# Listing the slots of a routed mixture of experts with one-hot products and gathering its rows, in place of scattering them into a table

## The chip, the cores and the metric

The program runs on one core of a Trainium2 chip. Five engines work from their own instruction streams: TensorE (PE in the profile; its weight loads PEld), VectorE (DVE), ScalarE (ACT), GpSimd (POOL) and SyncE (SP, which only issues transfers here). Semaphores tie them together. The metric is the device time of one execution in microseconds; what is compared is the median of several runs. A change of under about 0.2% of it, 1.4 us, is not told from none.

## What is computed

A chunked attention over 4 batches, 8 heads and 768 positions gives x, 3072 tokens of 512 features. A soft mixture of 8 experts with 4 slots each follows, and then a routed one, each token going to the two experts with the largest noisy logit:

```python
def _moe_ref(x, phi, w1, w2):                       # soft mixture: 32 slots in all
    logits = x @ phi
    d = softmax over tokens of logits               # [N, 32]
    slot_input = (d.T @ x).reshape(E, S_per_e, D)
    for e in range(E):
        slot_out[e] = np.maximum(slot_input[e] @ w1[e], 0.0) @ w2[e]
    c = softmax over slots of logits
    return c @ slot_out                             # so x is c [N, 32] times 32 rows

def _moe2_ref(x, w_gate, w_noise, noise, w1, w2):   # N, D, E, F = 3072, 512, 8, 1024
    noisy_logits = x @ w_gate + np.log1p(np.exp(x @ w_noise)) * noise
    top2 = the two largest of the 8;  top2_w = their softmax
    for e in range(E):
        for k in range(2):
            mask = top2[:, k] == e
            h = np.maximum(x[mask] @ w1[e], 0.0)
            out[mask] += top2_w[mask, k, None] * (h @ w2[e])
```

## The kernel before, in words

**Rows in place of tokens.** The soft mixture's output is c (32 coefficients a token) times 32 slot outputs. So the routed mixture never forms x: TensorE multiplies the slot outputs by w1b of each expert (`first_layer(e)`, line 826, eight of them), which gives G, 32 rows of 1024 per expert, kept by ScalarE as 128 x 256. A token's hidden layer is its 32 coefficients times G of its expert. `crow` holds for every token and each of its two choices a row of 34 words: the coefficients (as pairs of 16-bit halves), the gate and the token's number.

**Exactness by halves.** The products of the tiles run in 16 bits. G and W2 are each scaled by a power of two and split in a high and a low half. For G: VectorE takes maxima (1414), TensorE turns them (842), VectorE sets the scale (ending at line 1423), ScalarE writes the high halves, VectorE the low ones, and SP copies them into `Gs` by 16 transfers from one part of SBUF to another (line 442), for which it waits for both halves. For W2: `peak` (1370), `step_of`, `high` and `rest` (1400) on VectorE.

**Routing.** VectorE ranks every choice within its expert and so finds its slot, `posi`: 55 tiles of 128 slots, each tile of one expert, with some slots empty. GpSimd sends each choice's row to its slot in `slot_table`, a table in DRAM, by 48 indirect scatters of 128 rows (line 564). Ahead of that the table was cleared with one row for "empty" (line 546: 55 x 128 rows of 136 bytes), right behind the zeros for the output and in the queue of GpSimd; SP issues the load of the noise (line 408) at the same time. SP loads the table back in two transfers (449) once all scatters have landed. After `posi` VectorE orders the experts by their count (`perm`, line 1344) and works out the expert of each tile (`te`, `real`, lines 1347 to 1357).

**Streams.** SP asks for weights in 2 MB pieces into 15 slots of SBUF, each when its slot is free: w1a and w2a of the soft mixture in turn, then the eight w1b, then the first two W2 in the order of `perm` (lines 426, 427). It then waits for the first W2, tells VectorE (`w2_raw`), copies G's halves, and loads the table. What SP issues is in the order of its code, so a wait holds up all that stands behind it. The other six W2 are loaded in quarters while the tiles run.

**Tiles.** 55 in the order of the experts. For tile i ScalarE lays out the coefficients (`place`), TensorE turns them (850), multiplies by G's halves (855, waiting ahead of the first tile for all 16 copies), ScalarE and VectorE make the two halves of the relu, TensorE multiplies by W2's halves (864), ScalarE scales by the gate, and GpSimd adds the 128 rows into the output by an indirect DMA (573), which waits for the add before. A ring of four buffers lies between scale and add.

The order of each engine's instructions is written out by hand in its own block; nothing reorders it. The lines around the last w1b and the first W2 on SP read:

```python
sp.wait_ge(perm_ready, 1)
for k in range(2):
    used_a(9 + k)
    load_w2(k)
sp.wait_ge(w2_loaded[0], 16)
sp.sem_inc(w2_raw, 1)

sp.wait_ge(ghi_ready, E)
sp.wait_ge(glo_ready, E)
```

## Time and profile before

| | |
|---|---|
| median of 3 runs | 692.52 us (692.32 to 693.2) |
| profiled execution | 688.65 us; its span, from the first to the last instruction, 686.9 |
| TensorE busy | 546.7 us, 80% of the span; mean granted clock 0.897 of full speed |
| VectorE | 340.2 us, 50% |
| ScalarE | 255.8 us, 37% |
| GpSimd | 233.9 us, 34% |
| moved | 112.67 MB, mean 164 GB/s |

The profile is of one execution, so its times stand against its own 688.65 us. Times within it count from the span's start. A busy share over the whole span is a mean over stages with different limits: TensorE's busy share is low between 250 and 350 us and at its top after that. So the views that count are the chain of work that ended last, and then the timelines of single engines and the transfers in the stretches where it runs. In a timeline "[1.84 <-DMA x]" says that the engine was idle for 1.84 us ahead of the instruction and that a DMA into x ended the wait. A transfer's "us to landing" goes from its issue to its last byte.

### The profile page before, as it was taken

The page shows a single profiled execution, that of the slowest core. Times are in us where ns is not written, and L with a number is a line of the kernel's source. Part 1 is how long each engine was busy: PE and PEld are TensorE (multiplying, and loading weights), DVE is VectorE, ACT ScalarE, POOL GpSimd, SP SyncE. Part 2 cuts the span into 40 slices and gives each one's busy share as a digit, 9 for nine tenths or more (in the row PEclk, how much of TensorE's full clock was granted, in tenths as well). Part 3 has the DMA queues.
Part 4 walks back from the last instruction along what each step waited for, and adds up shares of the span by engine and source line. Part 5 has one row for each costly group of instructions (what it writes and reads, how often), then busy time and mean ns, then how long its engine had stood idle before and what let it go on. Part 6 is the DMA issues. An engine that isn't in the chain of part 4 may idle for free.

```text
span 686.9 us, 15631 instructions
## 1 busy us (share of the span) xinstructions
PE 546.7 (80%) x5188; PEld 329.9 (48%) x5189; DVE 340.2 (50%) x575; ACT 255.8 (37%) x553; POOL 233.9 (34%) x191
## 2 busy tenths in 40 slices
PE   4788888885968866640049999999999999999992
PEld 3677777774725543310025544454545454544440
DVE  4466565663672216618216666666666666422220
ACT  2666566772311002100114444344444444444430
POOL 2465554445000000478713323332323232322221
PEclk9899898886989989775559999999999999999997
DMA  5699988732999999990544545455555553333332
GB/s 142 216 231 235 263 236 244 199 92 88 310 124 399 398 397 406 409 379 19 133 62 93 112 103 110 104 108 106 107 107 107 107 107 46 46 46 46 46 47 31
DMA packets 103142, 112.67 MB, mean 164 GB/s; under 512 B 40160, under 2 KB 69648, under 8 KB 103104
## 3 DMA queue, kind: packets, MB, share of 16 engines
q1 hardware_dynamic: 91664, 89.28, 41.2%
q0 software_dynamic: 11440, 22.87, 21.3%
q8 instruction: 25, 0.41, 0.3%
q14 instruction: 13, 0.11, 0.0%
HBM read 87.27 MB, written 22.76 MB: 160 GB/s over the span
## 4 chain that ended last, share of the span: by engine, by line
PE 71%; POOL 8%; issue 7%; DVE 4%; DMA 4%; ACT 3%; SPq 0%; ACTq 0%; POOLq 0%; DVEq 0%
PE ps L864 42%; POOL slot_table L564 7%; PE ps L624 4%; PE ps L855 4%; PE ps L620 4%; PE ps L608 3%; PE ps L651 3%; DMA arena<-in_moe_w_dram 3%; PE ps L688 2%; PE ps L794 2%; PE ps L765 2%; PE ps L637 1%; PE ps L734 1%; PE ps L699 1%; ACT arena L953 1%
## 5 line engine op out<-in xcount | busy, mean ns | idle before, releaser
L864 PE MATMUL ps<-arena 128*128 x1320 | 299.8, 381 | 4.0 <-issue 3.3
L864 PEld LDWEIGHTS ps<-arena 128*128 128x128 f16 x1320 | 125.9, 98 | 143.1 <-issue 10.5
L1435 DVE SCALAR_TENSOR_TENSOR arena<-ps,arena 128x1024 f16<-128x1024 f32 x55 | 67.3, 1224 | 166.0 <-ACT arena L1041 166.0
L1041 ACT ACTIVATE arena<-ps 128x512 f16<-128x512 f32 x110 | 59.7, 595 | 137.0 <-PE ps L855 137.0
L573 POOL DMA_INDIRECT out_dram<-arena x27 | 48.8, 1807 | 107.8 <-ACT arena L1053 68.2
L564 POOL DMA_INDIRECT slot_table<-arena,zeros x48 | 50.7, 1057 | 29.8 <-DVE zeros L1333 15.5
L573 POOL DMA_INDIRECT out_dram<-logits,arena x14 | 26.2, 1870 | 70.6 <-ACT logits L1053 51.8
L1370 DVE TENSOR_REDUCE stat<-arena 128x1 f32<-128x2048 f32 x16 | 36.3, 2276 | 18.8 <-SPq L436 18.8
L620 PE MATMUL ps<-arena 128*128 128x16 f32 (+1 forms) x192 | 26.4, 277 | 22.3 <-issue 16.8
L573 POOL DMA_INDIRECT out_dram<-comb,arena x14 | 23.6, 1682 | 53.1 <-DMA out_dram<-logits,arena 28.4
L620 PEld LDWEIGHTS ps<-arena 128*128 128x128 f32 x192 | 25.1, 209 | 26.4 <-issue 26.4
L498 POOL COPY arena<-small 8x1536 f32<-8x1536 f32 x16 | 23.3, 1457 | 42.1 <-ACT arena L960 22.6
L1400 DVE SCALAR_TENSOR_TENSOR arena<-arena,stat 128x2048 f16<-128x2048 f32 x16 | 37.4, 2342 | 0.0
L855 PEld LDWEIGHTS ps<-small,arena 128*128 x440 | 29.5, 98 | 13.9 <-issue 0.9
L1050 ACT ACTIVATE small<-arena,stat 128x1 f32 (+1 forms) x55 | 16.2, 294 | 52.1 <-PE ps L864 43.1
L855 PE MATMUL ps<-small,arena 128*128 128x128 f16 x440 | 34.2, 220 | 0.7 <-ACT small L1033 0.7
L936 ACT COPY arena<-ps 64x512 f32<-64x512 f32 (+1 forms) x64 | 32.4, 506 | 2.2 <-PE ps L608 1.4
L651 PE MATMUL ps<-arena 128*32 128x128 f32 x768 | 25.6, 283 | 9.6 <-POOL arena L503 6.2
L921 ACT COPY arena<-ps 128x512 f32<-128x512 f32 (+1 forms) x32 | 14.6, 516 | 47.6 <-PE ps L608 47.6
L850 PE MATMUL ps<-ident,small 128*128 128x128 f16 x55 | 12.2, 221 | 25.1 <-ACT small L1027 24.7
L826 PE MATMUL ps<-arena,soT 128*32 128x256 f32 x256 | 23.1, 525 | 10.8 <-DMA arena<-in_moe_w_dram 10.8
L551 POOL IOTA small<- 128x8 int32 x1 | 0.1, 134 | 91.3 <-DVE soT L1241 91.3
(222 smaller groups left out, 732.8 us busy)
## 6 DMA issues: line engine op xcount, KB each, us to landing
arena<-in_moe_w_dram SPq DMA_DIRECT2D x20, 2048.0 KB, 22.2
arena<-in_moe_w_dram SPq DMA_DIRECT2D x12, 1024.0 KB, 5.5
arena<-in_moe_w_dram SPq DMA_DIRECT2D x24, 512.0 KB, 3.2
out_dram<-zeros POOLq DMA_DIRECT2D x2, 3200.0 KB, 19.4
arena<-in_q_dram SPq DMA_DIRECT2D x16, 384.0 KB, 3.6
arena<-in_k_dram SPq DMA_DIRECT2D x16, 384.0 KB, 4.3
arena<-in_v_dram SPq DMA_DIRECT2D x32, 176.0 KB
arena<-arena SPq DMA_DIRECT2D x16, 128.0 KB, 3.0
```

The lines of the kernel that those rows point to most:

```text
L564: pool.indirect_dma_start(out=table, out_offset=bass.IndirectOffsetOnAxis(ap=posi[:, kk, t:t + 1], axis=0), in_=crow[:, t, kk, :], in_offs ...
L573: pool.indirect_dma_start(out=out, out_offset=bass.IndirectOffsetOnAxis(ap=tab[:, i, ROW - 1:ROW].bitcast(I32), axis=0), in_=ysb[i % RING] ...
L620: mm(psS[:, t // 3, t % 3, :, 0:NM], qT[:, t * P:(t + 1) * P], mkB[:, :, bass.ds(g * NM, NM)], start=True, stop=True)
L624: last = mm(psS[j * Q:(j + 1) * Q, t // 3, t % 3, :, NM:KEYS], qT[:, c * CHUNK:(c + 1) * CHUNK], kB[:, :, c * CHUNK:c * CHUNK + WIN], star ...
L651: last = mm(psO[j * Q:(j + 1) * Q, t // 3, t % 3, :, :], aT[:, c * CHUNK:(c + 1) * CHUNK], vB[i][:, c // 2 + (1 - c % 2) * EV, :], start=T ...
L855: last = mm(psH[par][:, c // 4, (c % 4) * P:(c % 4 + 1) * P], Gs[:, bass.ds(expert, 1), c * P:(c + 1) * P].rearrange("p o n -> p (o n)"), ...
L864: last = mm(psY[par], hT[par][:, ph, c, :], W2[:, bass.ds(expert, 1), pw, c, :].rearrange("p o n -> p (o n)"), start=(c == 0 and ph == 0 a ...
L936: last = nc.scalar.copy(kB[own, h, LEFT + first:LEFT + first + tiles * P].rearrange("c (u p s) -> c u s p", p=P, s=2), psT[x][own, 0:tiles ...
L1041: nc.scalar.activation(hT[par][:, 0, 4 * n:4 * n + 4, :].rearrange("p c n -> p (c n)"), psH[par][:, n, :], ACT.Relu).then_inc(relu_act, 1)
L1370: V.tensor_reduce(wmax[:, n:n + 1], raw2[k][:, n * HALF:(n + 1) * HALF], AX, ALU.max, apply_absolute_value=True).then_inc(w2_peak, 1)
L1400: last = V.scalar_tensor_tensor(out=lo, in0=raw2[k][:, n * HALF:(n + 1) * HALF], scalar=sclW, in1=hi, op0=ALU.mult, op1=ALU.subtract)
L1435: V.scalar_tensor_tensor(out=hT[i % 2][:, 1].rearrange("p c n -> p (c n)"), in0=psH[i % 2].rearrange("p a n -> p (a n)"), scalar=0.0, in1= ...
```

## The change

**No table, but a list.** The rows of all choices are stored in order of token into `slot_rows` by one transfer (GpSimd, waiting for the gates), with 128 rows for "empty" behind them, stored where the table was cleared. Which choice is in which slot is found by products of one-hots. VectorE splits each slot number into tile (its upper bits) and column (its lower 7), writes them as 16-bit numbers, each twice side by side, and compares them with `iota16`, two numbers at a time: `in_tile`, 48 x 56 per partition, and `in_col`, 48 x 128 in four pieces. `marks` holds in_tile times the partition's number (ScalarE) and in_tile times the entry's number (VectorE). For each of the 48 entries TensorE multiplies in_col, turned, by marks, 128 x 112, and adds all up in one bank of PSUM: column by tile, the partition and the entry of whichever choice is there. `listing` runs these in four pieces of 12, two behind first layer 5 and two behind first layer 6. Five VectorE operations make of that the number of the row for each slot (`slot_row`), and GpSimd gathers each tile's rows with an indirect DMA, each waiting for the one before: eight ahead of the adds, then one behind each add. `place` waits for the gather of its tile. Constants are written by GpSimd.

**SP.** W2 of the first expert is asked for, when the order of the experts is known, ahead of the last three w1b. The second one waits for the list, in whose pieces it lands (slot 2).

**G's halves.** `Gs` has another layout, such that each copy moves 32 whole rows of 4 KB. SP copies the eight high halves and does not wait for the low ones, ScalarE issues the eight low ones. VectorE writes the low halves ahead of a register load (`scale_back(0)`) that stood ahead of them.

The diff, cut to its core:

```diff
 # SP
-            for k in range(2):
-                used_a(9 + k)
-                load_w2(k)
+            used_a(9)
+            load_w2(0)
+            for e in range(E - 3, E):
+                load_b(e)
             sp.wait_ge(w2_loaded[0], 16)
             sp.sem_inc(w2_raw, 1)
+            sp.wait_ge(listed, 1)
+            used_a(10)
+            load_w2(1)
             sp.wait_ge(ghi_ready, E)
-            sp.wait_ge(glo_ready, E)
-            for r in range(4):
+            for r in (0, 2):
                 for j in range(4):
-                    sp.dma_start(Gs[r * Q:(r + 1) * Q, :, j * FQ:(j + 1) * FQ],
-                                 G16[j * Q:(j + 1) * Q, r % 2, :, :]).then_inc(gs_loaded, 16)
+                    sp.dma_start(Gs[r * Q:(r + 1) * Q, j].rearrange("p e n -> p (e n)"),
+                                 G16[j * Q:(j + 1) * Q, 0].rearrange("p e n -> p (e n)")).then_inc(gs_loaded, 16)
...
 # GpSimd
-            pool.dma_start(table.rearrange("(i p) c -> p i c", p=P),
-                           trow[:, :].unsqueeze(1).to_broadcast([P, TILES, ROW])).then_inc(table_cleared, 16)
+            pool.dma_start(slot_rows[2 * N:2 * N + P], trow[:, :]).then_inc(spare_stored, 16)
...
-            for kk in range(2):
-                pool.wait_ge(rows_ready, kk + 1)
-                for t in range(NT):
-                    pool.indirect_dma_start(
-                        out=table, out_offset=bass.IndirectOffsetOnAxis(ap=posi[:, kk, t:t + 1], axis=0),
-                        in_=crow[:, t, kk, :], in_offset=None).then_inc(rows_scattered, 16)
+            pool.wait_ge(gates_placed, 1)
+            pool.dma_start(slot_rows[0:2 * N].rearrange("(p r) c -> p (r c)", p=P),
+                           crow.rearrange("p t k c -> p (t k c)")).then_inc(rows_stored, 16)
+            def gather(i):
+                if i:
+                    pool.wait_ge(gathered, i * 16)
+                pool.indirect_dma_start(
+                    out=tab[:, i, :], out_offset=None, in_=slot_rows,
+                    in_offset=bass.IndirectOffsetOnAxis(ap=slot_row[:, i:i + 1], axis=0)).then_inc(gathered, 16)
...
             for i in range(TILES):
                 add(i)
+                if i + AHEAD < TILES:
+                    gather(i + AHEAD)
 # TensorE
+                for j in range(n * PER, (n + 1) * PER):
+                    last = mm(ps[:, 2, 0:2 * IDS], in_col[:, j, :], marks[:, j].rearrange("p a i -> p (a i)"),
+                              start=(j == 0), stop=(j == ENT - 1))
...
+            for e in range(2, 6):
                 first_layer(e)
+            listing(0)
+            listing(1)
+            first_layer(6)
+            listing(2)
+            listing(3)
+            first_layer(7)
 # ScalarE
+            nc.scalar.activation(marks[:, :, 0], in_tile, ACT.Copy, scale=pid[:, 0:1]).then_inc(part_marked, 1)
...
+            act.wait_ge(glo_ready, E)
+            for r in (1, 3):
+                for j in range(4):
+                    act.dma_start(Gs[r * Q:(r + 1) * Q, j].rearrange("p e n -> p (e n)"),
+                                  G16[j * Q:(j + 1) * Q, 1].rearrange("p e n -> p (e n)")).then_inc(gs_loaded, 16)
 # VectorE
+            V.tensor_tensor(in_tile.rearrange("p j (i s) -> p j i s", s=2), twos(tile16, IDS), ids(ENT, IDS),
+                            ALU.is_equal).then_inc(in_tile_ready, 1)
...
+            for n in range(LP):
+                own = slice(n * PER, (n + 1) * PER)
+                V.tensor_tensor(in_col[:, own].rearrange("p j (c s) -> p j c s", s=2), twos(col16[:, own], P),
+                                ids(PER, P), ALU.is_equal).then_inc(in_col_ready, 1)
...
             V.tensor_copy(perm, rank).then_inc(perm_ready, 1)
+            dve.wait_ge(listed, 1)
+            V.tensor_scalar(empty, ps[:, 2, 0:IDS], 0.0, pid[:, 1:2], ALU.is_equal, ALU.mult)
+            link(V.tensor_scalar(row_f, ps[:, 2, 0:IDS], float(ENT), -float(ENT), ALU.mult, ALU.add))
...
+            V.tensor_copy(slot_row, row_f).then_inc(slot_row_ready, 1)
```

How the change moves instructions shows at three places. A row is one instruction (x3: three alike), with its line, operation, what it writes and reads, and the semaphores it waits for.

On SP, between the last w1b and G's copies, before (`arena` is SBUF; `in_moe2_w1_dram` is w1b, `in_moe2_w2_dram` W2; TENSOR_LOAD reads an expert's number from `perm`):

```order
L396 DMA arena<-in_moe2_w1_dram 128x4x1024 [waits down_done]
L396 DMA arena<-in_moe2_w1_dram 128x4x1024 [waits up_done]
L396 DMA arena<-in_moe2_w1_dram 128x4x1024 [waits g_done]
L426 TENSOR_LOAD zeros [waits down_done,perm_ready]
L426 ISA x2
L427 ISA
L427 DMA arena<-in_moe2_w2_dram 128x8x512
L426 TENSOR_LOAD zeros [waits up_done]
L426 ISA x2
L427 ISA
L427 DMA arena<-in_moe2_w2_dram 128x8x512
L442 DMA arena<-arena 32x8x256 [waits w2_loaded0,glo_ready,ghi_ready]
```

and after:

```order
L450 TENSOR_LOAD zeros [waits down_done,perm_ready]
L450 ISA x2
L451 ISA
L451 DMA arena<-in_moe2_w2_dram 128x8x512
L420 DMA arena<-in_moe2_w1_dram 128x4x1024 [waits down_done]
L420 DMA arena<-in_moe2_w1_dram 128x4x1024 [waits up_done]
L420 DMA arena<-in_moe2_w1_dram 128x4x1024 [waits g_done]
L450 TENSOR_LOAD zeros [waits w2_loaded0,up_done,listed]
L450 ISA x2
L451 ISA
L451 DMA arena<-in_moe2_w2_dram 128x8x512
L471 DMA arena<-arena 32x2048 [waits ghi_ready]
```

The first W2, with the wait for the order of the experts, has moved ahead of three w1b, and the second one now waits for the first W2's landing and for the list.

On VectorE, from the last slot number to the tile table, before (`logits` and `small` hold routing scratch, `zeros` the integers: posi, perm):

```order
L1333 CAST zeros<-small 128x24 [waits chain]
L1338 TENSOR_REDUCE small<-small 128x8 [waits rows_ready]
L1339 TENSOR_TENSOR small<-small 128x64 [waits chain]
L1341 TENSOR_SCALAR small<-small 128x8 [waits chain]
L1342 TENSOR_TENSOR small<-small 128x64 [waits chain]
L1343 TENSOR_REDUCE small<-small 128x8 [waits chain]
L1344 CAST zeros<-small 128x8 [waits chain]
L1347 TENSOR_TENSOR small<-small 128x8
```

and after:

```order
L1413 CAST small<-small 128x96
L1421 TENSOR_TENSOR arena<-small,iota16 128x2688 [waits chain]
L1424 TENSOR_TENSOR arena<-arena,entry16 128x48x56 [waits in_tile_ready]
L1429 TENSOR_TENSOR arena<-small,iota16 128x1536 x4
L1433 TENSOR_REDUCE small<-small 128x8
L1434 TENSOR_TENSOR small<-small 128x64 [waits chain]
L1436 TENSOR_SCALAR small<-small 128x8 [waits chain]
L1437 TENSOR_TENSOR small<-small 128x64 [waits chain]
L1438 TENSOR_REDUCE small<-small 128x8 [waits chain]
L1439 CAST zeros<-small 128x8 [waits chain]
L1442 TENSOR_SCALAR small<-ps,pid 128x56 [waits listed]
```

The one-hots stand between the slots and the order of the experts (1344 before, 1439 after), and a wait for the list between that order and the tile table.

On TensorE, from first layer 5 to the turn of G's maxima, before (`soT` are the slot outputs, `ps` is PSUM):

```order
L826 MATMUL ps<-arena,soT 32x256 [waits g_ready,wB_loaded5]
L826 MATMUL ps<-arena,soT 32x256 x15
L826 MATMUL ps<-arena,soT 32x256 [waits g_ready,wB_loaded6]
L826 MATMUL ps<-arena,soT 32x256 x15
L826 MATMUL ps<-arena,soT 32x256 [waits g_ready,wB_loaded7]
L826 MATMUL ps<-arena,soT 32x256 x15
L842 MATMUL ps<-ident,small 8x128 [waits gmax_ready]
```

and after, from behind first layer 5 to first layer 7:

```order
L889 MATMUL ps<-arena 128x112 [waits in_col_ready,part_marked,entry_marked]
L889 MATMUL ps<-arena 128x112 x11
L889 MATMUL ps<-arena 128x112 [waits in_col_ready]
L889 MATMUL ps<-arena 128x112 x11
L870 MATMUL ps<-arena,soT 32x256 [waits g_ready,wB_loaded6]
L870 MATMUL ps<-arena,soT 32x256 x15
L889 MATMUL ps<-arena 128x112 [waits in_col_ready]
L889 MATMUL ps<-arena 128x112 x11
L889 MATMUL ps<-arena 128x112 [waits in_col_ready]
L889 MATMUL ps<-arena 128x112 x11
L870 MATMUL ps<-arena,soT 32x256 [waits g_ready,wB_loaded7]
L870 MATMUL ps<-arena,soT 32x256 x15
```

Of the 48 products of the list, 24 stand behind first layer 5 and 24 behind first layer 6, each of which waits for its w1b.

## Rows read from the trace of the kernel before

**Rows 1.** The chain that ended last, in order of time: start us, us, what.

```profile
281.74 1.06 POOL slot_table L564
...
345.86 2.18 DMA slot_table<-arena,zeros
...
350.68 0.28 PE ps L850
...
354.30 5.15 PE ps L864 x16
```

**Rows 2.** SP's timeline of 235 to 350, then L442's issues to landing.

```profile
284.51 13.70 SPq L427 DMA_DIRECT2D arena<-in_moe_w_dram  x2
...
331.33 10.89 SPq L442 DMA_DIRECT2D arena<-arena  x16
...
DMA to landing us min/median/max: 2.6/3.0/3.2
```

**Rows 3.** VectorE's timeline: start us, us, engine, line, op, out<-in, shapes, count.

```profile
268.98 0.36 DVE L1287 TENSOR_TENSOR logits<-logits,small 128x192 f32<-128x192 f32 x1
...
283.32 0.17 DVE L1344 CAST zeros<-small 128x8 int32<-128x8 f32 x1
...
283.60 0.62 DVE L1349 TENSOR_TENSOR comb<-small 128x448 f32<-128x448 f32 x1
...
287.87 0.41 DVE L1357 CAST zeros<-small 128x56 int32<-128x56 f32 x1
...
307.04 4.48 DVE L1370 TENSOR_REDUCE stat<-arena 128x1 f32<-128x2048 f32 x2 [18.76 <-SPq L436]
...
321.63 2.70 DVE L1414 TENSOR_REDUCE small<-arena 128x1 f32<-128x256 f32 x8
...
326.62 0.20 DVE L1423 RECIPROCAL stat<-stat 128x8 f32<-128x8 f32 x1
```

**Rows 4.** Busy time by stretch: us, engines' busy time, clock, DMA share, GB/s.

```profile
187.00:204.00 17.00, 11.01 (x75) 4.68 (x71) 13.20 (x22) 2.64 (x5) 0.00 (x0) 0.80 1.12 101
...
212.00:239.00 27.00, 24.98 (x532) 16.27 (x530) 6.52 (x21) 1.01 (x2) 0.00 (x0) 1.00 1.04 398
```

**Rows 5.** All DMA issues: out<-in, queue, count, KB each, median us to landing.

```profile
arena<-in_moe_w_dram SPq DMA_DIRECT2D x24, 512.0 KB, 3.2
...
slot_table<-trow POOLq DMA_DIRECT2D x1, 935.0 KB, 36.3
...
arena<-in_moe_noise_dram SPq DMA_DIRECT2D x1, 96.0 KB, 38.1
```

**Rows 6.** TensorE's timeline: start us, us, line, op, shapes, [idle before <- releaser].

```profile
199.21 7.62 PE L734 MATMUL ps<-arena 128*32 128x512 f32 x48 [1.20 <-ACT arena L1000]
...
234.08 0.44 PE L782 MATMUL ps<-ident,small 128*128 128x128 f32 x2
...
238.46 0.44 PE L782 MATMUL ps<-ident,small 128*128 128x128 f32 x2
...
258.75 1.95 PE L794 MATMUL ps<-arena,small 128*32 128x128 f32 x64 [0.59 <-DMA arena<-in_moe_w_dram]
...
285.82 3.55 PE L826 MATMUL ps<-arena,soT 128*32 128x256 f32 x32 [2.40 <-DMA arena<-in_moe_w_dram]
...
301.59 1.94 PE L826 MATMUL ps<-arena,soT 128*32 128x256 f32 x32 [1.84 <-DMA arena<-in_moe_w_dram]
...
351.68 1.23 PE L855 MATMUL ps<-small,arena 128*128 128x128 f16 x8 [0.74 <-ACT small L1033]
```

**Rows 7.** DMA packets, MB, share of 16 engines: 165 to 190, then 195 to 200.

```profile
q0 software_dynamic: 1710, 6.88, 92.0%
...
q1 hardware_dynamic: 1252, 0.04, 2.8%
...
q1 hardware_dynamic: 888, 0.05, 67.4%
```

**Rows 8.** The same of 332 to 344, the hardware queue.

```profile
q1 hardware_dynamic: 4352, 2.10, 72.5%
```

**Rows 9.** L573, the adds into the output, issue to landing.

```profile
DMA to landing us min/median/max: 4.4/4.8/5.6
```

More of the change, by code:

```diff
@@ L156, in attention_moe_moe @@
         sclG = stat[:, E:2 * E]
-        posi = zeros[:, 0:2 * NT].bitcast(I32).rearrange("p (k t) -> p k t", k=2)
+        ENT = 2 * NT
+        LP = 4
+        PER = ENT // LP
+        IDS = 56
+        posi = zeros[:, 0:ENT].bitcast(I32)
+        slot_row = zeros[:, 184:184 + IDS].bitcast(I32)
+        posf = small[:, 448:448 + ENT]
+        tile_i, col_i = [small[:, 496 + ENT * i:496 + ENT * (i + 1)].bitcast(I32) for i in range(2)]
+        tile16, col16 = [small[:, ENT * i:ENT * (i + 1)].bitcast(F16).rearrange("p (j s) -> p j s", s=2)
+                         for i in range(2)]
+        empty = small[:, 96:96 + IDS]
+        row_f = small[:, 160:160 + IDS]
+        in_col = at(0, 0, ENT * P // 2).bitcast(F16).rearrange("p (j c) -> p j c", c=P)
+        in_tile = at(2, 0, ENT * IDS // 2).bitcast(F16).rearrange("p (j i) -> p j i", i=IDS)
+        marks = at(2, ENT * IDS // 2, ENT * IDS).bitcast(F16).rearrange("p (j a i) -> p j a i", a=2, i=IDS)
         te, real = [zeros[:, 64 + 56 * i:120 + 56 * i].bitcast(I32) for i in range(2)]
@@ L285, in attention_moe_moe @@
         ranks_done = sem("ranks_done")
-        rows_ready = sem("rows_ready")
+        gates_placed = sem("gates_placed")
+        rows_stored = sem("rows_stored")
+        in_tile_ready = sem("in_tile_ready")
+        entry_marked = sem("entry_marked")
+        part_marked = sem("part_marked")
+        in_col_ready = sem("in_col_ready")
+        listed = sem("listed")
+        slot_row_ready = sem("slot_row_ready")
+        gathered = sem("gathered")
         te_ready = sem("te_ready")
         perm_ready = sem("perm_ready")
-        rows_scattered = sem("rows_scattered")
-        table_loaded = sem("table_loaded")
-        table_rest = sem("table_rest")
         g_done = sem("g_done")
@@ L416, in _, with load_b @@
                 load_a(n)
-            for e in range(E):
+            def load_b(e):
                 if e < 7:
@@ L575, in add @@
                     in_=ysb[i % RING], in_offset=None, compute_op=ALU.add).then_inc(added, 16)
+            AHEAD = 8
+            pool.wait_ge(spare_stored, 16)
+            pool.wait_ge(rows_stored, 16)
+            pool.wait_ge(slot_row_ready, 1)
+            for i in range(AHEAD):
+                gather(i)
             pool.wait_ge(out_zeroed, 32)
-            pool.wait_ge(table_loaded, 16)
-            pool.wait_ge(table_rest, 16)
             for i in range(TILES):
                 add(i)
+                if i + AHEAD < TILES:
+                    gather(i + AHEAD)
             pool.wait_ge(added, 16 * TILES)
@@ L837, in _, with listing @@
             mm(ps[:, 6, E:2 * E], allone[:, :], rt, start=True, stop=True).then_inc(ranks_done, 1)
-            for e in range(2, E):
-                first_layer(e)
+            def listing(n):
+                if n == 0:
+                    pe.wait_ge(entry_marked, 1)
+                    pe.wait_ge(part_marked, 1)
+                pe.wait_ge(in_col_ready, n + 1)
+                for j in range(n * PER, (n + 1) * PER):
+                    last = mm(ps[:, 2, 0:2 * IDS], in_col[:, j, :], marks[:, j].rearrange("p a i -> p (a i)"),
+                              start=(j == 0), stop=(j == ENT - 1))
+                if n == LP - 1:
+                    last.then_inc(listed, 1)
+            for e in range(2, 6):
+                first_layer(e)
+            listing(0)
[4 more added lines that the diff above has]
+            first_layer(7)
             pe.wait_ge(gmax_ready, 1)
@@ L1016, in _, with keep_g @@
             nc.scalar.activation(pair[:, 2, :], pair[:, 1, :], ACT.Exp).then_inc(gap_exp, 1)
-            for e in range(E):
+            def keep_g(e):
                 act.wait_ge(g_done, e + 1)
                 nc.scalar.copy(G[:, e, :], ps[:, 4 + e % 2, 0:FQ]).then_inc(g_ready, 1)
+            for e in range(3):
+                keep_g(e)
+            act.wait_ge(in_tile_ready, 1)
+            act.wait_ge(list_const, 4)
+            nc.scalar.activation(marks[:, :, 0], in_tile, ACT.Copy, scale=pid[:, 0:1]).then_inc(part_marked, 1)
+            for e in range(3, E):
+                keep_g(e)
             def place(i, par, early=False):
@@ L1344, in _ @@
             V.tensor_copy(perm, rank).then_inc(perm_ready, 1)
+            dve.wait_ge(listed, 1)
+            V.tensor_scalar(empty, ps[:, 2, 0:IDS], 0.0, pid[:, 1:2], ALU.is_equal, ALU.mult)
+            link(V.tensor_scalar(row_f, ps[:, 2, 0:IDS], float(ENT), -float(ENT), ALU.mult, ALU.add))
+            link(V.tensor_tensor(row_f, row_f, ps[:, 2, IDS:2 * IDS], ALU.add))
+            link(V.tensor_tensor(row_f, row_f, empty, ALU.add))
+            V.tensor_copy(slot_row, row_f).then_inc(slot_row_ready, 1)
             link(V.tensor_tensor(end, begin, cnt, ALU.add))
@@ L1430, in _ @@
                                        ).then_inc(glo_ready, 1)
+            scale_back(0)
             def low(i):
```

58 lines of the change are left out of this document (40 added, 18 removed).

## The prediction

> **What bounds the kernel now.** I read the chain of work that ended last first, then the stretches ahead of its longest piece. The program falls into attention (to about 165 us), the first mixture of experts (to 262), routing and G (to 354) and the tiles of the second mixture, in which TensorE hardly idles; the change can win only ahead of the first tile, at 354.30 [rows 1]. There the chain runs over GpSimd's 48 scatters, from 281.74 to the last landing at 348.04, and then over the load of the table. A second chain ends almost as late. The first W2 lands at 307.04, VectorE halves it (14.6 us to 321.63), takes G's maxima and sets its scale (5.2, to 326.82), and SP copies G's halves in 16 transfers [rows 2, 3]. These start 0.68 apart from 331.33 and land 2.6 to 3.2 after, so the last landed near 344.3. TensorE could have gone on there. It did so at 350.68, 3.62 ahead of 354.30 [rows 1]. Taking the scatters away is therefore worth 6.3 us, if nothing else on the second chain moves.
>
> The second chain hangs on the weight stream: pieces of 2 MB at 398 GB/s [rows 4], 5.25 us each, in the order asked for, so what delays the stream early delays W2. And it is delayed early. From 187 to 204 the DMA engines are all busy and move 101 GB/s [rows 4]. This is the clear of the slot table: 935 KB, issued at 167.9 behind the zeros for the output, landed 36.3 us later, on the software queue. It shares the engines with the load of the noise (96 KB in 3072 packets of 32 bytes), landed after 38.1 us, near 206 [rows 5], and the weights queue behind the noise. The first mixture then waits for weights: its last product starts at 258.75, when its weights land [rows 6].
>
> **The table clear goes.** 935 KB become 17. By 190 the software queue had moved 6.88 of its 7.5 MB, which is all of the zeros and a third of the clear, and noise had 1820 packets left. In 195 to 200, with the clear still on two thirds of the engines, 888 of them passed [rows 7]: the rest takes 10 us at most, 3.4 if the free third did it all. The weights then start between 192 and 199 instead of about 204. The third piece also waits for the first slot sums (a third of 7.62 us from 199.21, so 201.7 [rows 6]), lands at 209 to 217, and the last, seven pieces on, at 246 to 253. TensorE's own pace gives the other limit: one expert takes 4.38 when nothing is late (234.08 to 238.46), so the last product comes two experts on, at 247.2, and 0.8 for what stands ahead of it: 248.0 [rows 6]. I allow one more for unevenness and take 249.0: **9.7 us earlier**; bounds 10.7 and 5.2. What follows, up to the ranks, is a chain of small VectorE operations that moves as a whole.
>
> **Listing on VectorE delays W2's request.** SP asks for the first W2 when the order of the experts is known (283.49). The listing now stands ahead of that. Two casts go (0.4), five small operations come (0.9), and six one-hots: two of 2688 elements, four of 1536. No row has an operation with two 16-bit inputs. The nearest have two 32-bit inputs, one of them a word that is read again and again, as here: 192 elements 0.36, 448 elements 0.62 [rows 3], so 1.02 ns an element and 0.16 fixed (about half of it hidden where nothing is waited for). By elements the 11520 cost 11.7 + 0.8 = 12.5 us; by bytes, half the slope, 5.85 + 0.8 = 6.6. I take bytes: each step reads the same 4-byte words, with two numbers in each, both of them wanted. So the order is known 7.1 later in its chain (13.0 at the other end): 283.5 - 9.7 + 7.1 = **280.9**. For this price there is a page, the Trainium skill, VectorE: DVE Perf Modes, section "The perf-mode tier table": two-input operations run at two elements a cycle on 16-bit data in SBUF and at one on 32-bit; by it the six take the lower price, and no row here shows it.
>
> **The queue runs dry, and W2 goes first.** The fifth w1b landed at 285.8 [rows 6] and now comes at 272 to 276; the store of the rows, 0.84 MB, is some 2.1 us of that stretch. SP holds the last three w1b behind its wait for the order, so the DMA engines idle. W2's request follows 1.0 after the order (283.49 to 284.51 [rows 2]); 2 MB from an empty queue take 1.9 + 5.25 (512 KB land in 3.2 [rows 5], 1.3 of it moving). W2 lands at +8.15 from the order, the sixth w1b at **+13.4**, the seventh at +18.7.
>
> **The listing on TensorE stands behind those.** Its order is first layer 5, 24 products, first layer 6, 24 products. The same first layer took 3.55 at 285.82 and 1.94 at 301.59, and eight products of 128 columns took 1.23 after an idle stretch [rows 6]. At the slow rate: 13.4 + 3.55 + 3.7 = 20.7, then 3.55 + 3.7, listed at +27.9. At the fast one the seventh w1b sets it: 18.7 + 1.94 + 1.85 = +22.5. I take **+25**, about the middle, since both rates stand in this stretch: listed at **305.9**. VectorE waits for that with everything else queued behind: five operations of 56 elements (1.0), the tile table (4.9, to 288.28), the halving (14.6), G's maxima and scale (5.2) [rows 3]. The halving stands ahead of G's scale in the kernel before too; now it starts at 305.9 + 5.9 = 311.8 instead of 307.04, with W2 long there. Scale at **331.6**.
>
> **G's copies.** VectorE's low halves end 3.75 after the scale (331.24 - 326.82 = 4.42 before; a register load of 1.0 now stands behind them, and ScalarE's 0.41 a piece becomes the pace). SP's eight transfers start at +3.35, ScalarE's eight at +3.8. At 0.68 apart and 2.8 to land, the last is there at 3.8 + 4.7 + 2.8 = **+11.3**, where 16 on one queue took 17.5 [rows 2, 3]. If a transfer of 32 whole rows issues faster than one of 256 pieces, in 0.45, +9.8. So 342.9, and 3.62 on, the first tile: **346.5**.
>
> **What is hidden.** The eight gathers ahead wait for each other: from 306.9 on, some 3.5 us each (a scatter's pitch of 1.3 and 2.2 to land [rows 1]), the two that ScalarE needs first are there by 314 and all by 335, under G's copies to 342.9. If that cover went, they would set the first tile, at 339. ScalarE's product of 2688 elements, some 3 us, lies beside a TensorE that waits for weights. In the tiles GpSimd puts a gather of 1.3 between two adds (rival 4).
>
> **The sum.** 354.30 to 346.5 is -7.8 us; the tiles keep their length. Profiled, 688.65 - 7.8 = 680.9. The median of the three runs is 3.9 above the profiled run, so 692.52 - 7.8 = **684.7 us**.
>
> **Rivals.**
> (1) *The one-hots cost by elements.* 5.9 later: 690.6 us. For it: no row shows 16-bit pairs. Against: the bytes.
> (2) *The split of G's copies saves nothing.* From 332 to 344 the transfers kept the DMA engines 72.5% busy [rows 8], so these and not SP may set the pace. The last then lands 13 us after the first start, at +16.4: 689.8. Against: 2.10 MB went there in 4352 packets, 480 bytes each, 175 GB/s, and larger ones go at 398. The Trainium skill, DMA: Bandwidth & Descriptors, section "Issuing engines are not separate DMA queues", has several issuing engines share the 16 DMA engines and save only issue time; where the engines are the limit, that rule gives this rival's time.
> (3) *The clear did not hold up the weights.* If the small noise packets did so by themselves, nothing is given back early; the first tile comes at 346.5 + 9.7 = 356.2 and the run takes 694.4: **slower** by 1.9. It decides from an early shift of under 1.9 us on. Against: the 888 packets in 5 us beside the clear.
> (4) *The gathers hold up the adds.* An add lands 4.4 to 5.6 after its start [rows 9], and the next waits for that; a tile takes some 5.8. If the gather's 1.3 comes on top, adds come every 6.9 and the ring of four is used up after some ten tiles: 45 x 1.1 = 50 us, about 734, **slower**. Against: an add's issue is 1.8 of its 4.8, so the gather fits into the wait.
>
> **How the numbers follow.** Forecast 684.7: 0.68. Rival 1: 0.12; 2: 0.08; 3: 0.07; 4: 0.05. The forecast's own bounds (early shift -1.0 to +4.5, listing -2.5 to +2.9, copies -1.5) don't all fall on one side: 680.5 to 689. The range reaches on to rivals 1 and 2: **680 to 691**. About 0.2%, 1.4 us, is what a measurement can tell from nothing. Forecast and rivals 1 and 2 are faster, but for 0.05 of late ends: faster 0.83; same 0.06, with a little of rival 3; slower 0.11, the rest of 3 and 4.
>
> **What would show it.** In the trace after: 300 GB/s and more from 193 on, where it was 101; the first mixture's last product at 248 to 250 with no DMA ahead of it; one-hots of 1.56 and about 0.9 us; an idle DMA stretch between the fifth w1b and W2; VectorE idle some 25 us until the list; the first tile at 344 to 349, released by G's copies and not by a gather; tiles as long as before. I am wrong if the first tile starts after 352, or if the tiles lengthen.

## The result: 692.42 us before, 682.84 us after

Timed beside the kernel before, the changed one takes **682.84 us** (median of 4 runs, 681.69 to 683.1; before 692.42, 691.13 to 693.2): a ratio of 0.986, interval 0.9842 to 0.9879. The forecast was 684.7, in a range of 680 to 691. The profiled execution of after took 682.82 with a span of 681.1.

In the chain of work that ended last (start us, us, what), GpSimd's scatters [rows 1] have gone. It now runs over W2's request, the stream of weights, the list's products, VectorE's halving and G's copies:

```profile
280.46 0.49 SPq L450
...
281.90 14.87 DMA arena<-in_moe_w_dram
296.81 3.64 PE ps L870 x32
300.45 1.80 PE ps L889 x24
302.25 1.86 PE ps L870 x32
304.11 1.30 PE ps L889 x24
305.44 0.28 DVE small L1442
...
311.12 4.40 DVE stat L1471 x2
...
340.66 5.22 DMA arena<-arena
345.97 0.28 PE ps L912
...
349.56 5.16 PE ps L926 x16
```

TensorE's timeline (start us, us, line, op, shapes, [idle before <- releaser]) shows the two long waits of this stretch, and ahead of them the first mixture's last product, which started at 258.75 before [rows 6]:

```profile
248.29 1.95 PE L838 MATMUL ps<-arena,small 128*32 128x128 f32 x64 [0.29 <-DMA arena<-in_moe_w_dram]
...
296.81 3.64 PE L870 MATMUL ps<-arena,soT 128*32 128x256 f32 x32 [21.11 <-DMA arena<-in_moe_w_dram]
300.38 1.87 PE L889 MATMUL ps<-arena 128*128 128x112 f16 x24
302.18 1.93 PE L870 MATMUL ps<-arena,soT 128*32 128x256 f32 x32
304.05 1.35 PE L889 MATMUL ps<-arena 128*128 128x112 f16 x24
306.96 1.93 PE L870 MATMUL ps<-arena,soT 128*32 128x256 f32 x32 [1.56 <-DMA arena<-in_moe_w_dram]
...
345.97 0.26 PE L912 MATMUL ps<-ident,small 128*128 128x128 f16 x1 [16.22 <-DMA arena<-arena]
```

VectorE's timeline has the one-hots (the prediction's 1.56 and about 0.9 each), the order of the experts (L1439; 283.32 before [rows 3]) and the wait for the list:

```profile
272.49 1.56 DVE L1421 TENSOR_TENSOR arena<-small,iota 128x2688 f16<-128x2688 f16 x1
274.08 1.56 DVE L1424 TENSOR_TENSOR arena<-arena,entry 128x2688 f16<-128x2688 f16 x1
275.56 3.56 DVE L1429 TENSOR_TENSOR arena<-small,iota 128x1536 f16<-128x1536 f16 x4
...
280.26 0.17 DVE L1439 CAST zeros<-small 128x8 int32<-128x8 f32 x1
305.44 0.28 DVE L1442 TENSOR_SCALAR small<-ps,pid 128x56 f32<-128x56 f32 x1 [25.01 <-PE ps L889]
```

The busy time by stretch and the issue of the noise answer to [rows 4] and [rows 5]: 260 GB/s where 101 went, and the noise landed after 21.9 us instead of 38.1, at 189.3.

```profile
187.00:204.00 17.00, 11.02 (x76) 4.33 (x78) 13.19 (x21) 2.42 (x4) 0.00 (x0) 0.80 0.77 260
```

```profile
arena<-in_moe_noise_dram SPq DMA_DIRECT2D x1, 96.0 KB, 21.9
```

### The profile page after: what moved, and what is told of

It reads as the page before. It is cut to its first block, busy times and chain, and to the rows that moved or that the text cites. A ratio compares the mean times of both kernels' runs of the same rounds, so it can differ in the third digit from the quotient of the medians.

```text
span 681.1 us, 15773 instructions
## 1 busy us (share of the span) xinstructions
PE 543.2 (80%) x5236; PEld 330.0 (48%) x5237; DVE 347.0 (51%) x589; ACT 258.4 (38%) x554; POOL 242.0 (36%) x203
## 4 chain that ended last, share of the span: by engine, by line
PE 68%; DVE 10%; DMA 8%; issue 5%; ACT 4%; POOL 1%; ACTq 1%; SPq 1%; DVEq 0%; POOLq 0%
PE ps L926 40%; DMA arena<-in_moe_w_dram 5%; PE ps L668 4%; PE ps L917 4%; PE ps L664 3%; PE ps L652 3%; PE ps L695 3%; PE ps L732 2%; PE ps L838 1%; PE ps L809 1%; PE ps L778 1%; ACT arena L1015 1%; PE ps L743 1%; ACTq L1133 1%; PE ps L681 1%
## 5 line engine op out<-in xcount | busy, mean ns | idle before, releaser
L602 POOL DMA_INDIRECT arena<-slot_rows,zeros x55 | 57.8, 1050 | 66.0 <-DVE zeros L1446 36.2
L664 PE MATMUL ps<-arena 128*128 128x16 f32 (+1 forms) x192 | 25.2, 270 | 21.9 <-issue 16.5
L870 PE MATMUL ps<-arena,soT 128*32 128x256 f32 x256 | 19.6, 463 | 24.3 <-DMA arena<-in_moe_w_dram 24.3
L668 PE MATMUL ps<-arena 128*32 128x112 f32 x768 | 31.0, 330 | 0.0
```

Source lines behind the costliest of these rows:

```text
L602: pool.indirect_dma_start(out=tab[:, i, :], out_offset=None, in_=slot_rows, in_offset=bass.IndirectOffsetOnAxis(ap=slot_row[:, i:i + 1], a ...
L664: mm(psS[:, t // 3, t % 3, :, 0:NM], qT[:, t * P:(t + 1) * P], mkB[:, :, bass.ds(g * NM, NM)], start=True, stop=True)
L668: last = mm(psS[j * Q:(j + 1) * Q, t // 3, t % 3, :, NM:KEYS], qT[:, c * CHUNK:(c + 1) * CHUNK], kB[:, :, c * CHUNK:c * CHUNK + WIN], star ...
```

## A measure that scatters less: time from attention's end

Single executions of the kernel before differ by as much as the change is worth: 19 of them, timed beside the first experiments, took 685.84 to 695.69 (median 691.24). So the traces had to be made comparable. Three further traces of before and one of after, both unchanged, did that.

> The kernel before once more, for a second trace of it. The profiled execution of before took 688.65 us, its timed runs 692.3 to 693.2; the changed kernel's profiled execution and its runs agree (682.82 and 682.84). If the 3.9 us are a scatter of single executions of the kernel before, this trace gives 691 to 693.5 and shows where they lie: either in the stretch of the table clear and the noise (187 to 206 us), which my theory takes for the changeable part, or (rival) in the tiles, whose adds collide with weights. If the profile itself shortens a run, it gives 688 to 689 again.

> The kernel before, a third trace. In the two so far attention ends (first zeros issued) at 164.84 and 158.72 us, and the span ends 522.06 and 522.62 behind that. Theory: single executions differ by attention's length alone, so the span minus attention's end is 521.5 to 523.5 here too, whatever the time. Rival: the tail differs as well (by 2 us or more).

> The kernel before, a fourth trace; the same as for the third: tail of 521.5 to 523.5 us behind attention's end by the theory, and an end of attention anywhere from 158 to 172.

> The changed kernel once more, for a second trace. Its first one ended attention at 164.26 and its span 516.82 behind that. Theory: the tail is 516 to 518 again. If attention ends near 164 again, as in all seven variants of the changed kernel traced so far (161.8 to 165.0), some 3 us of the measured difference between the kernels lie ahead of anything that the change touches.

They took 683.09, 688.25, 681.95 and, after, 681.95 us. The first fits neither value that was expected of it, and neither place that was named for the scatter, the stretch of the clear or the tiles: in these traces nearly all of it lies in attention. Attention ends where GpSimd issues the zeros for the output, here in the first traces of before and after:

```profile
164.84 3.09 POOL L543 DMA_DIRECT2D out_dram<-zeros  x2
164.26 3.08 POOL L567 DMA_DIRECT2D out_dram<-zeros  x2
```

In the four traces of before that is at 164.84, 158.72, 164.21 and 156.53 us, and the span ends 522.06, 522.62, 522.29 and 523.67 behind it. (The fourth trace lies just outside what was expected of it: a tail of up to 523.5, an end of attention from 158 on.) The length of attention goes with the clock that TensorE was granted in it, which is a mean of its two levels, 1.2 and 2.4 GHz, as a share of the upper one. These are busy times of the stretch 0 to 155, of before, its fourth trace and after (columns as in [rows 4]; the clock is the first number behind the five engines):

```profile
0.00:155.00 155.00, 121.31 (x1910) 107.56 (x1911) 91.58 (x166) 96.20 (x173) 74.09 (x79) 0.88 0.76 206
```

```profile
0.00:155.00 155.00, 114.64 (x1969) 100.66 (x1970) 99.09 (x177) 100.12 (x180) 76.62 (x80) 0.95 0.78 206
```

```profile
0.00:155.00 155.00, 121.08 (x1915) 107.25 (x1916) 91.61 (x169) 96.00 (x174) 73.81 (x78) 0.87 0.75 206
```

From 40 to 120 us it was 0.88, 0.98, 0.88 and 1.00 in the four traces of before and 0.85 and 0.87 in the two of after. The timed runs point the same way: of 40 executions of before in four rounds, the five with a mean clock of 0.909 or more took 683.24 to 688.01, the nine below 0.895 took 690.44 to 695.69. What makes the clock differ, no run shows.

So I compare by the distance from attention's end, worked out from one trace each as the start of the first tile minus the issue of the zeros:

| kernel | zeros issued | first tile | distance | timed, us |
|---|---|---|---|---|
| before, four traces | 156.53 to 164.84 | 345.91 to 354.30 | 189.38 to 190.02 | 692.42; beside the experiments 691.24, 689.46, 690.51 |
| **after**, two traces | 164.26, 164.13 | 349.56, 348.79 | 185.30, 184.66 | 682.84 |
| clear put back | 161.84 | 356.60 | 194.76 | 693.69 |
| before, clear early | 172.53 | 354.30 | 181.77 | 688.82 |
| no pairs | 164.04 | 357.06 | 193.02 | 690.30 |
| one queue for G's copies | 164.31 | 348.69 | 184.38 | 682.25 |
| perm first | 164.96 | 342.17 | 177.21 | 672.93 |
| W2 last | 163.93 | 336.93 | 173.00 | 670.38 |
| list early | 163.36 | 332.11 | 168.75 | 666.35 |
| all in another order | 163.66 | 318.24 | 154.58 | 652.05 |

By this measure the change brings the first tile 4.7 us forward (189.67 to 184.98, means), and the span's end 6.2 (522.7 to 516.5), since the tiles are about 1.5 shorter. The medians differ by 6.6 to 9.6. What is left of that may be attention: after's ended near 164 in both traces, and before's timed runs, with a median span of 689.4 and a tail of 522.7, would have it near 167. That is a subtraction, not a trace, and nothing that the change touches lies there. Why those runs had the longer attention stays open.

The measure scatters too. In the eight traces of after and its variants without the clear, the first mixture's last product starts 83.2 to 85.1 us behind attention's end, though none of their edits reaches that far up. A difference of under 2 us between two traces is therefore not told from none. Nor is one of 1.4 us between medians of different rounds: those of before alone lie between 689.46 and 692.42.

## The experiments

**The clear.** The old table's clear was put back into the changed kernel, at its old place; nothing reads that table (core of the edit).

```diff
             pool.dma_start(slot_rows[2 * N:2 * N + P], trow[:, :]).then_inc(spare_stored, 16)
+            pool.dma_start(table.rearrange("(i p) c -> p i c", p=P),
+                           trow[:, :].unsqueeze(1).to_broadcast([P, TILES, ROW])).then_inc(table_cleared, 16)
```

> The changed kernel with the old table's clear put back where it was (935 KB into a table that nothing reads), nothing else. Theory: the clear beside the noise holds up the weight stream by some 10 us and all behind it hangs on the stream: last product of the first mixture at 258 to 259 instead of 248.3, first tile at 359, 691 to 694 us. Rival: the noise's small packets alone hold it up, and the clear is innocent: no change, 682 to 684 us, last product at 248 to 249.

693.69 us (689.0 to 697.75, 10 runs): slower than before (ratio 1.005, 1.0013 to 1.0087). Busy time of 187 to 204 and TensorE's timeline:

```profile
187.00:204.00 17.00, 11.01 (x76) 3.58 (x72) 11.58 (x19) 1.83 (x3) 0.00 (x0) 0.80 1.07 129
```

```profile
256.40 1.95 PE L843 MATMUL ps<-arena,small 128*32 128x128 f32 x64 [0.23 <-DVE small L1330]
```

129 GB/s, against 260 in after and 101 before, and the last product 94.6 us behind attention's end, where it was 84.0 in after and 93.9 before. The clear is worth 9.5 us at the first tile (194.76 against after's 185.30), and without that gain **the listing is slower than the scatters it replaces**: by 5.1 us at the first tile (one trace against the mean of four), by 2.4 in the timed medians. The prediction's rival 3, that the noise's packets alone hold the weights up, falls.

The same clear was then moved in the kernel *before*, to 146 us, where the DMA engines are mostly idle (a share of 0.17 from 142 to 164; core of the edit):

```diff
+            pool.wait_ge(const_ready, 2)
+            pool.dma_start(table.rearrange("(i p) c -> p i c", p=P),
+                           trow[:, :].unsqueeze(1).to_broadcast([P, TILES, ROW])).then_inc(table_cleared, 16)
             spread_memv(B - 1, PPB - 2, PAIRS)
```

> The kernel before with its table clear issued ahead of the last but one spread of mem_v (about 149 us, where the DMA engines are nearly idle until 165), nothing else. Theory: this alone gives back the weight stream's 10 us, and both the scatters and G's chain move with it: last product of the first mixture at 248 to 250, first tile at 344 to 346, 682 to 685 us, as fast as the whole change. Rival: the clear still runs when the zeros and the noise are issued, or holds up the last loads of v: 686 to 692 us.

688.82 us (ratio 0.9966, 0.9938 to 0.9994): some 2 us, where 682 to 685 had been expected; the rival's second reason holds. Behind attention it does nearly what was expected, 7.9 us by the distance; but attention got longer, to 172.53. GpSimd's timeline (start us, us, line, op, [idle before <- releaser]) shows it waiting 13.88 us for the last pair, where before it waited 5.75 (at 161.81):

```profile
146.27 2.55 POOL L537 DMA_DIRECT2D slot_table<-trow  x1
...
169.50 1.46 POOL L498 COPY arena<-small 8x1536 f32<-8x1536 f32 x1 [13.88 <-ACT arena L960]
```

ScalarE, which ends that wait, had itself waited 10.9 us for a load of v, and from 150 to 168 the DMA engines were busy to a share of 0.96, where it was 0.16 before. So in both places tried the clear's cost went to what loaded beside it: here the last pieces of v. To remove it was right; to move it is no substitute, at least not to this place.

**The pairs.** The one-hots compared number by number, same types and sizes:

```diff
             def twos(x, n):
-                return x.unsqueeze(2).to_broadcast([P, x.shape[1], n // 2, 2])
+                return x[:, :, 0].unsqueeze(2).to_broadcast([P, x.shape[1], n])
```

> The changed kernel with the one-hots compared number by number instead of in pairs: same 16-bit types and sizes, but the number that is compared with is one 16-bit value read again and again, and not two side by side. Theory: the fast rate of the six operations (1.56 us for 2688 elements, 0.87 for 1536) comes from reading two 16-bit numbers a step from each input, so they fall to about one element a step, 2.8 and 1.65 us: the order of the experts is known 5.5 to 6 us later, and all behind it, 687 to 690 us. Rival: the 16-bit type alone does it: 1.5 to 1.6 and 0.85 to 0.9 us as now, 681 to 684 us.

VectorE's timeline:

```profile
273.33 2.96 DVE L1421 TENSOR_TENSOR arena<-small,iota 128x2688 f16<-128x2688 f16 x1
276.33 2.96 DVE L1424 TENSOR_TENSOR arena<-arena,entry 128x2688 f16<-128x2688 f16 x1
279.20 6.76 DVE L1428 TENSOR_TENSOR arena<-small,iota 128x1536 f16<-128x1536 f16 x4
```

All slow down to 1.1 ns an element, the price of rival 1: the six take 12.68 us instead of 6.68. The run takes 690.3 us, no faster than before (ratio 1.001, 0.998 to 1.004). 16-bit types alone bring nothing here; the value stored twice, side by side, does.

**G's copies on one queue.** All 16 issued by SP, the low ones behind a wait:

```diff
-            for r in (0, 2):
+            for r in (0, 2, 1, 3):
+                if r == 1:
+                    sp.wait_ge(glo_ready, E)
```

> The changed kernel with all 16 copies of G's halves issued by SP (the new layout of 4 KB rows kept; the eight low ones behind a wait for the low halves), ScalarE issuing none. Theory after the result: the copies are paced by the DMA engines (the first starts 3.36 behind the scale, the last lands 11.9 later, 2.1 MB at 177 GB/s, on two queues), so one queue takes as long: last landing 15 to 15.8 behind the scale, 682 to 684 us. Rival, the prediction's own reading: issue sets the pace at 0.68 a transfer, so one queue lands 13.7 behind the first start: 17.1 behind the scale, 684.6 us.

682.25 us, as fast as after. SP's issues and their time to landing:

```profile
L473 SPq DMA_DIRECT2D arena<-arena x16: 587/592/683, 333.0 to 342.6; - x16
...
DMA to landing us min/median/max: 2.3/2.4/2.7
```

The last landed at 345.00, 12.05 behind the first start (332.95); on two queues it was 11.92 (333.96 to 345.88), each transfer taking twice as long. This is SP's half there:

```profile
DMA to landing us min/median/max: 2.4/4.6/5.0
```

One queue issues a transfer every 0.64 us, and each lands 2.4 behind its issue, so the issue alone would give 12. On two queues it is the engines: from 336.5 to 344 they were fully busy (a share of 1.03) and moved 229 GB/s. The two limits stand on top of each other, so the equal times of the two runs do not tell which one holds; the landing times and the share do. Before, with 512-byte pieces issued every 0.69 us, it was 13.05.

**The order.** Three runs change one place each in after. All 48 products of the list ahead of first layer 5:

```diff
-            for e in range(2, 6):
+            for e in range(2, 5):
                 first_layer(e)
-            listing(0)
-            listing(1)
-            first_layer(6)
-            listing(2)
-            listing(3)
-            first_layer(7)
+            for n in range(LP):
+                listing(n)
+            for e in range(5, E):
+                first_layer(e)
```

> The changed kernel with all 48 products of the list ahead of first layer 5 instead of behind 5 and 6, so that no product of the list waits for a w1b. Theory: listed at 280 to 283 instead of 305.4, the tile table done by 288, the halving of W2 starts at its landing (291.7) instead of 311.0 and ends at 306; then G's last w1b (306.9) sets the scale at 312 instead of 330.6; G's copies 15.3 later, first tile at 330 to 333: 663 to 667 us. Rival: VectorE's halving was late for W2's landing and G's copies wait for something else as well (the eight gathers, which then meet the weight stream): first tile at 340 or later, 673 to 683 us.

666.35 us (665.77 to 669.99), within what was expected. TensorE's timeline: the list is done at 278.4, and the wait for the weights, which was on the chain, is followed by nothing of the list:

```profile
275.17 3.22 PE L889 MATMUL ps<-arena 128*128 128x112 f16 x48 [1.57 <-ACT arena L1086]
295.72 3.64 PE L870 MATMUL ps<-arena,soT 128*32 128x256 f32 x32 [17.33 <-DMA arena<-in_moe_w_dram]
```

The first W2 asked for behind all eight w1b (core of the edit):

```diff
-            for e in range(E - 3):
+            for e in range(E):
                 load_b(e)
             sp.wait_ge(perm_ready, 1)
             used_a(9)
             load_w2(0)
-            for e in range(E - 3, E):
-                load_b(e)
```

> The changed kernel with the first W2 asked for behind all eight w1b, as before the change; all else kept. Theory: the three w1b need not wait for the order of the experts any more; they land at about 280, 285 and 290, the list is done near 289 instead of 305.4, W2 lands near 296 and is halved from there, scale near 315.6, first tile near 334.5: 666 to 670 us, so asking for W2 first costs some 15 us in this order of TensorE's work. Rival: W2's halving ahead of G's scale is what counts and W2's later landing eats the gain: 678 us or more.

670.38 us (median of 4, 661.35 to 670.84), 0.4 above what was expected. First layer 5 starts at 281.36 instead of 296.81:

```profile
281.36 3.64 PE L868 MATMUL ps<-arena,soT 128*32 128x256 f32 x32 [5.05 <-DMA arena<-in_moe_w_dram]
```

The list is done at 289.7; now W2's own landing, at 298.35, starts the halving. Asking for W2 first costs 12.3 us at the first tile, where 15 had been expected.

The order of the experts ahead of the one-hots on VectorE (its block moved up, and the wait for the zeroed output with it; core of the edit):

```diff
+            num = held[:, 0, :]
...
+            V.tensor_copy(perm, rank).then_inc(perm_ready, 1)
             for kk, oh in enumerate((oh0, oh1)):
                 link(V.tensor_tensor(tmp, pos, oh, ALU.mult))
```

> The changed kernel with the order of the experts worked out ahead of the one-hots on VectorE (the wait for the zeroed output moves with it). Theory: the order is known 7.3 us earlier, near 273, so SP asks for W2 about when the fifth w1b lands and the DMA engines don't run dry; W2 lands near 281, the sixth and seventh w1b near 286 and 291; the list is done near 295 instead of 305.4: first tile 10 earlier, 671 to 675 us. Rival: the one-hots, now later, hold up the list as much: no gain, 681 us or more.

672.93 us (670.47 to 676.54). VectorE's and TensorE's timelines have the order of the experts and the end of the list:

```profile
272.82 0.17 DVE L1413 CAST zeros<-small 128x8 int32<-128x8 f32 x1
296.64 1.35 PE L889 MATMUL ps<-arena 128*128 128x112 f16 x24
```

The order is known at 272.99, 108.0 behind attention's end instead of 116.2. This is worth 8.1 us at the first tile; the list, at 298.0, had been expected at 295.

**All of it.** The two moves of the list and of the order, all w1b ahead of W2, the second W2 asked for behind G's high copies, and W2's halving behind G's scale and low halves, beside the copies. Of the edit this shows the last part alone, on VectorE; the six lines that it adds stood ahead of G's maxima in after:

```diff
             for e in range(E):
                 dve.wait_ge(ghi_ready, e + 1)
                 V.scalar_tensor_tensor(out=G16[:, 1, e, :], in0=G[:, e, :], scalar=sclG[:, e:e + 1],
                                        in1=G16[:, 0, e, :], op0=ALU.mult, op1=ALU.subtract
                                        ).then_inc(glo_ready, 1)
+            peak(0, 0)
+            peak(0, 1)
+            step_of(0)
+            high(0)
+            rest(0, 0)
+            rest(0, 1)
             scale_back(0)
```

> The changed kernel in another order, nothing else: the order of the experts ahead of the one-hots; the whole list ahead of first layer 5; all w1b ahead of W2; VectorE sets G's scale and writes its low halves ahead of W2's halving, so that W2 is halved beside G's copies; the second W2 asked for behind G's high copies. Theory: the last w1b lands near 290.5, scale near 296, copies landed near 311.5, W2 halved near 314.5, first tile near 316 instead of 349.6: 647 to 652 us. Rival: the copies meet W2's load, and W2's halving becomes the end of the chain, later than that: 652 to 660 us.

**652.05 us** (651.23 to 653.65, 4 runs): 0.9457 of before (0.9417 to 0.9496), and 30.8 us below the changed kernel. That is the upper edge of the 647 to 652 expected, with the first tile 2.2 late. VectorE's timeline: the scale at 299.5, then W2's halving, ending at 317.8. TensorE's, below it, has the copies there at 314.5 and the first tile at 318.24.

```profile
296.57 0.42 DVE L1505 TENSOR_REDUCE small<-arena 128x1 f32<-128x256 f32 x1 [6.38 <-ACT arena L1078]
...
299.27 0.20 DVE L1514 RECIPROCAL stat<-stat 128x8 f32<-128x8 f32 x1
...
303.31 4.47 DVE L1467 TENSOR_REDUCE stat<-arena 128x1 f32<-128x2048 f32 x2
...
313.15 4.62 DVE L1497 SCALAR_TENSOR_TENSOR arena<-arena,stat 128x2048 f16<-128x2048 f32 x2
```

```profile
314.63 0.26 PE L908 MATMUL ps<-ident,small 128*128 128x128 f16 x1 [16.00 <-DMA arena<-arena]
...
318.24 5.55 PE L922 MATMUL ps<-arena 128*128 x16 [0.70 <-ACT arena L1108]
```

VectorE's idle time ends with the last w1b, and the chain that ended last runs over the weight stream, the scale and the copies of G: these bound this stretch now. The halving ended only 0.5 us ahead of the first tile, so it is the next limit, and the rival's end of the chain was close.

## Why the prediction held, step by step

The path that the prediction laid out held, one term of its sum was mis-sized, G's copies, and that the time came out so close is partly luck, as the end of this section shows. Distances from attention's end are used, since the two profiled executions ended it 0.6 us apart.

- **The early shift**, forecast 9.7: the first mixture's last product started 93.9 behind attention's end before [rows 6] and 84.0 after, 9.9 earlier. Its cause, disputed by rival 3, was shown by the clear put back. The noise landed at 189.3, ahead of the 192 to 199 allowed for the start of the weights. Two signs did not come: from 193 to 204 it was 244 GB/s and not 300, while SP's next request waited 13.5 us for the first mixture's slot sums; and the last product was released by its weights, after an idle 0.29 us. In the second trace of after VectorE released it, after 0.26, so the stream and TensorE's own pace end together there.
- **The order of the experts**, 7.1 later in its chain: 118.66 became 116.17, so 7.4 later once the shift is taken off. The price by bytes was right, and the run without pairs shows that the other price was a real alternative: its one-hots took 6.0 longer (rival 1 said 5.9), and its first tile came 7.7 later, of which 1.1 stood already at the first mixture's last product, which that edit does not reach. The Trainium skill, VectorE: DVE Perf Modes, section "The perf-mode tier table", gives two-input operations on 16-bit data twice the rate of 32-bit ones: the trace agrees for pairs (0.58 ns an element against 1.02 [rows 3]). The run without pairs (1.1) does not contradict the Trainium skill: the section "Mode 2×_1P — pack two bf16 into one 32-bit read" of that page asks for a step of one from each number to the next, and there one operand is the same number read again and again.
- **The list**, 25 behind the order: 25.0. Two misses cancel in it. W2 landed 11.2 behind the order instead of 8.15, because 2 MB from an empty queue, with three more such loads asked for right behind, took 10.2 us from their issue, where I had put 7.15 together from a 512 KB row; that made the sixth and seventh w1b 3 us later each. And 24 products took 1.87 and 1.35 us, where I had allowed up to 3.7.
- **From the list to G's scale**: 25.2 (305.44 to 330.60), 25.7 in the sum.
- **G's copies**, 11.3 behind the scale: 15.3. This is the term that was mis-sized. I let the spread of the issue over two queues shorten them, and set rival 2 aside because larger packets go at 398 GB/s, a figure of loads from memory. From SBUF to SBUF they don't: 2.1 MB took 11.9 us, 176 GB/s, in packets of 4 KB, and with the engines fully busy they moved 229 GB/s. So rival 2 was right in its mechanism and nearly in its price (16.4). The Trainium skill's rule for it, DMA: Bandwidth & Descriptors, section "Issuing engines are not separate DMA queues", agrees with the trace: one queue and two took 12.05 and 11.92 us.
- **The tiles** don't lengthen (rival 4): from the first tile to the span's end 331.5 and 331.4 after, 332.5 to 334.3 before, so they got 1.1 shorter between the two profiled executions, which the sum does not have. GpSimd's gathers stand in its waits for the adds, as forecast.

So the first tile came at 349.56, not at 346.5 or in the 344 to 349 named as its sign: 4.0 late by the copies, 0.9 early by the rest. The profiled execution took 682.82 where the sum has 680.9. The time was still 1.9 below the forecast, because the sum was carried over to the median by adding the 3.9 us that lay between before's profiled run and its timed runs. After's profiled run and timed runs agree (682.82 and 682.84); the 3.9 came of the scatter of before's executions, which in the traces is attention's, and don't stand around every span. The number came out this close by luck, with two errors of opposite sign.

## What to carry to other kernels

Price a change by what it takes off a shared resource as well as by what it replaces: here a clear that was done long before anything waited for it held up the weights, which cost 9.5 us at the first tile, and its removal paid for a listing that was by itself slower than the scatters. When a load is asked for "first" on a queue that also waits for a computed number, everything behind it inherits that wait; and a product that needs no weights should not stand behind one that does (16.6 us here). Compare traces from a point behind the part that scatters.

## What the runs showed that I had not expected

- The length of attention, some 165 us, differs by 8 us between executions of the same program, with a granted clock of 0.88 to 0.95 in it; everything behind it has the same length to within 1.6 us in four traces.
- A copy of 2.1 MB within SBUF runs at 176 GB/s from its first start to its last landing, on one queue or two, less than half of what loads from memory reach (398 [rows 4]). Larger pieces change that little: in the middle of the copies, before moved 215 GB/s at a share of 0.89 of the engines (334 to 343, the scatters among it), after 229 at 1.03.
- 2 MB asked for on an idle queue, with three more behind, took 10.2 us to land, twice the pitch of 5.1 in a running stream. Why, no run shows.
- A gather of one tile's rows took 2.3 to 6.7 us to land (median 3.4); the longest was the first, issued at 307.48 beside the second W2's load:

```profile
DMA to landing us min/median/max: 2.3/3.4/6.7
```
